# A second MLP tiled as three tiles of 768 tokens instead of four batches of 576

## The chip, the cores and the metric

The program runs on one core of a Trainium2 chip. The metric is device time in microseconds (us). Five engines work side by side, each through its own instructions in order: TensorE (PE: matmuls; PEld: loads of the stationary operand), VectorE (DVE), ScalarE (ACT), GpSimd (POOL) and SyncE (SP, which here only issues DMA transfers). They meet through semaphores.

## The reference

Three stages follow each other on 4 batches of 576 tokens with 512 features; all is float32.

```
x = attention(q, k, v)                       # 8 heads of 64, local and strided masks
h = gelu(x @ w_in); u, v = halves of h       # first MLP, with a gate that mixes tokens
x = x + (u * (w_sg @ layernorm(v) + b_sg)) @ w_out
xn = (x - mean(x)) / sqrt(var(x) + 1e-6) * g_ln      # over the 512 features
out = x + relu(xn @ w_ch1) @ w_ch2           # second MLP: 512 -> 2048 -> 512
```

Tokens are independent of each other in the last two lines, so that the second MLP can be cut anywhere along the 2304 tokens.

## The kernel before

Features lie on the partitions (4 chunks of 128), tokens along the free dimension. Each float32 product is made of three matmuls of rounded parts: the high part of one operand by high, high by low, low by high. So every operand has a high copy (ACT rounds it) and a low one (DVE or POOL subtracts the high copy from the source).

Attention and first MLP. Batches pass in periods: while batch b runs through the first MLP, attention of batch b+1 is mixed in. `last_period` has batch 3 alone: 5 groups of matmuls for v, 8 for u, 8 that mix tokens (NMIX), 8 for the output (NOUT, `add_out`). In it ACT, DVE and POOL also begin the second MLP: they round and split the first weights and build the operands of batch 0.

Layer norm before the second MLP. For a batch n and half h it takes two statistics, both means over the features: of x (numbers r = 4n, 4n+1 for the two halves) and of the centred squares (r = 4n+2, 4n+3). For each r the four chunks are added in three additions (`sum_chunk`), ACT rounds the sum (`sum_hi`), DVE or POOL makes its low part (`split_sum`, which counts `acc_lo_ready`), and PE multiplies both by a matrix of 1/512 (`statistic(r)`, two matmuls, which wait for `acc_lo_ready >= r + 1`). Then come `centre`, `squares`, and for the variance a way through memory: `copy_variance` (ACT), `store_variance`, `load_variance`, `invert_roots` and `spread_rstd` (POOL, with small DMAs), and at last `normalise_x` (DVE).

Second MLP. Its two matrices are each multiplied in a seven-product form for 2x2 blocks (FORMS = 7, products P1, P2, P6, P7, P5, P3, P4 in this order). The operands of a set of four quarters are combined by `form_t1` to `form_t4`, rounded by `form_high` (ACT) and split by `split_form` (DVE); the weights' combinations come from `sum_weights` (POOL, four additions of 128x256 for a unit) or `sum_second` (the second matrix), then `first_high`, `rest_high` (ACT), `split_first`, `split_rest` (DVE). A quarter is half the features by half a batch: two chunks of 288 tokens. The first matrix runs by tile n (one batch) and four locksteps q; the lockstep m = 4n + q has seven products of 12 matmuls, each of them 128x128 by 288 columns, in a pair of PSUM banks. A product is drained into `stage` by `copy_p1` (ACT) and `c11, u2, u3, u4_c22, c12, c21` (DVE); ACT applies `rectify`, and SP stores it (`store_hidden`). Four pairs of banks rotate (`TURNS`): a product waits until the one four turns before it is drained. The second matrix runs by tile n, product i and piece p: 28 steps of 12 matmuls for a tile; `load_hidden` brings the hidden values back into `res`, `add_residual` (POOL) and `store_y` finish.

Within the first matrix POOL and DVE also finish the layer norm of batches 2 and 3: statistic r is summed in lockstep m = r - 8 (from r = 10 at m = 2) and multiplied by PE behind P1 of the next lockstep.

POOL's order around the border is what the prediction leans on. In `last_period` it splits the gated values, then runs `sum_weights(2)` to `(5)`; in lockstep 0 of `hidden_tile` it first runs `sum_weights(6)` and `(7)`:

```python
for q in range(LOCKSTEPS):
    m = n * LOCKSTEPS + q
    r = late_sum(m)
    if m == 0:
        sum_weights(EARLY + 2)
        sum_weights(EARLY + 3)
```

Of the kernel before, what the change touches and what calls it, by code (L numbers as in the profile page):

```python
# [23 lines left out]
P = 128  # L24
# [72 lines left out]
assert S % RP == 0  # L97
LOCKSTEPS = UNITS // 2
PIECES = UNITS // 2
SETS = B + B * PIECES  # L100
STEPS2 = FORMS * PIECES
LN_BANK = 2
# [3 lines left out]
Y_QUARTER = (1, 4, 2, 3)  # L106
FREED_BY = (3, 0, 1, 2)
STAGE_AT = [tuple(range(4))]
for _m in range(B * LOCKSTEPS + B - 1):
# [11 lines left out]
LATE_FIRST = 4 * 2 + 2  # L121
LATE_STATS = 4 * B - LATE_FIRST
LATE_NORMS = range(2, B)
TURNS = {}
for _m in range(B * LOCKSTEPS + B):
    for _i in range(FORMS):
        TURNS["product", _m, _i] = len(TURNS)
        if _m < B * LOCKSTEPS:
# [7 lines left out]
def form_of(g):  # L136
    return g % FORMS if g < B * FORMS else (g - B * FORMS) % STEPS2 // PIECES


def set_of(g):  # L140
    if g < B * FORMS:
        return g // FORMS
    g -= B * FORMS
    return B + g // STEPS2 * PIECES + g % PIECES


def fill_of(e, i):
    if e < B:
        return e * FORMS + i
    e -= B  # L150
    return B * FORMS + e // PIECES * STEPS2 + i * PIECES + e % PIECES
# [23 lines left out]
def sequence_block_kernel(nc, qT, kT, vW, w_in, g1, w_sgT, b_sg, w_out, g2, w_ff, masks, eye, out):  # L175
    with ExitStack() as ctx:
# [7 lines left out]
        with ExitStack() as early:  # L184
            early_pad = sb("early_pad", [P, (B - 1) * KC * S], F32, early)
            acc_a = sb("acc_a", [P, HALF], F32, early)
            acc_hi_a = sb("acc_hi_a", [P, HALF], F32R, early)
            acc_lo_a = sb("acc_lo_a", [P, HALF], F32R, early)
            early_gap = sb("early_gap", [P, 3, HALF], F32, early)
# [62 lines left out]
        res4 = res[:].rearrange("p (b c t) -> p b c t", b=B, c=KC)  # L252
        wsg_raw_last = res4[:, 1, 0, :]
        mask_raw = res4[:, 1, 1, 0:3 * P]
        wsg_raw = res4[:, 2, :, :]
        wout_raw = res4[:, 3, :, 0:DM]
# [16 lines left out]
        with ExitStack() as norm:  # L273
# [4 lines left out]
            sq = sb("sq", [P, 3, HALF], F32, norm)  # L278
        xr = sb("xr", [P, KC, S])
        norm_memory = ((rstd_a, acc_a, acc_hi_a, acc_lo_a), (rstd, acc, acc_hi, acc_lo))  # L280
        unit_memory(2)
        xf_hi = sb("xf_hi", [P, FORMS, 2, HALF], F32R)
        xf_lo = sb("xf_lo", [P, FORMS, 2, HALF], F32R)
        for u in range(3, UNITS):
            unit_memory(u)
        stage = sb("stage", [P, 2, 4, HALF], F32)
        sq_last = sb("sq_last", [P, HALF], F32)

        x_dram = nc.dram_tensor("x_scratch", (B, P, KC * S), F32, kind="Internal").ap()
# [3 lines left out]
        hid_dram = nc.dram_tensor("hid_scratch", (B, 4, P, UNITS, HALF), F32, kind="Internal").ap()  # L293
# [63 lines left out]
        raw_in = [sem(f"raw_in{i}") for i in range(4)]  # L357
# [9 lines left out]
        def res_at(b, chunk, first, n):  # L367

            return res[:, bass.ds(b * (KC * S) + (chunk * S + first), n)]
# [9 lines left out]
        def wait_stage(engine, m, i):  # L379

            if m > B * LOCKSTEPS:
                engine.wait_ge(y_added, 4 * (m - 1 - B * LOCKSTEPS) + Y_QUARTER[FREED_BY[i]])
# [3 lines left out]
        def output_at(i):  # L386

            return xr[:, i // 2 * 2:i // 2 * 2 + 2, i % 2 * HALF:(i % 2 + 1) * HALF]

        def product_at(m, i):  # L390

            return pair_bank[TURNS["product", m, i] % NPAIRS][:, :, 0:HALF]
# [5 lines left out]
        def square_at(n, h, c):  # L398

            if n in LATE_NORMS:  # L400
                return sq[:, c, :] if c < 3 else sq_last[:]
# [8 lines left out]
        def wait_product(engine, m, i):  # L410

            if m < B * LOCKSTEPS:
                engine.wait_ge(product_ready, m * FORMS + i + 1)
            else:
                engine.wait_ge(step_ready, (m - B * LOCKSTEPS) * STEPS2 + (i + 1) * PIECES)
# [11 lines left out]
        def wait_pair(engine, turn):  # L427
# [3 lines left out]
            elif turn == 1:  # L431
                engine.wait_ge(xc_done, 2 * (LATE_NORMS[0] + 1))
# [3 lines left out]
        def half_at(n, h):  # L436

            return res4[:, n, :, h * HALF:(h + 1) * HALF]

        def quarter_at(e, i):  # L440

            if e < B:
                return res4[:, e, i // 2 * 2:i // 2 * 2 + 2, i % 2 * HALF:(i % 2 + 1) * HALF]
            j = (e - B) % PIECES
            return res4[:, i, j, :].rearrange("p (k t) -> p k t", k=2)
# [5 lines left out]
        def wait_slot(engine, g):  # L451
# [3 lines left out]
            elif g < (B + 1) * FORMS:  # L455
                engine.wait_ge(product_ready, (g // FORMS * LOCKSTEPS - 1) * FORMS + g % FORMS + 1)
            else:
                engine.wait_ge(step_ready, g - (B + 1) * FORMS + 1)

        def wait_quarter(engine, e, i):  # L460

            if e < B:
                engine.wait_ge(xn_done, 2 * (e + 1))
            else:
                engine.wait_ge(raw_in[i], 16 * ((e - B) // PIECES + 1))

        def wait_unit(engine, g):
# [4 lines left out]
            elif u <= 2:  # L472
                engine.wait_ge(group_ready, (B - 1) * len(GROUPS) + NGELU)
            elif u <= 5:
# [66 lines left out]
        def form_t3(engine, e):  # L541
# [3 lines left out]
            if e >= B:  # L545
# [24 lines left out]
        def split_form(engine, g):  # L570

            slot = g % FORMS
            engine.wait_ge(xh_ready, g + 1)
            engine.tensor_tensor(xf_lo[:, slot, :, :], form_source(g), xf_hi[:, slot, :, :].bitcast(F32),  # L574
# [55 lines left out]
        def _(sp):  # L630
# [36 lines left out]
            def save_x(b):  # L667
                sp.wait_ge(res_done, (b + 1) * NOUT + 1)
                sp.dma_start(x_dram[b], res[:, b * KC * S:(b + 1) * KC * S]).then_inc(x_saved[b], 16)

            def save_half(b, h):
                sp.wait_ge(res_done, b * NOUT + (h + 1) * KC + 1)
                sp.dma_start(x_dram[b].rearrange("p (c t) -> p c t", c=KC)[:, :, h * HALF:(h + 1) * HALF],
# [9 lines left out]
            def load_first(g):  # L683
# [3 lines left out]
                else:  # L687
                    sp.wait_ge(product_ready, ((B - 1) * LOCKSTEPS + u // 2) * FORMS + P2 + 1)
                sp.dma_start(f_raw[u][:], w_ff[g, :, 0:NFIRST * BLOCK]).then_inc(f_in[u], 16)

            def load_rest(g):
                u = g % UNITS
                if g >= UNITS:
                    sp.wait_ge(product_ready, ((B - 1) * LOCKSTEPS + u // 2 + 1) * FORMS)
# [21 lines left out]
            def load_hidden(n, i):  # L716
# [1398 lines left out]
```

## Time and profile before

| what | value |
|---|---|
| time, median of 3 runs (lowest, highest) | 658.82 us (658.79, 658.95) |
| span of the profiled execution | 657.4 us |
| PE busy, matmuls | 649.9 us, 99% |
| DVE, ACT, POOL busy | 529.6, 361.0, 247.3 us |
| DMA moved | 98.25 MB |

The span reaches from the first to the last instruction of one profiled execution; the page gives no time of its own for that execution, so the median of the runs stands for it, 1.4 us above the span. The busy time of PE counts pipelined matmuls that overlap, so that it says only that PE seldom stands still; how fast it goes is read from the distance between starts.

### The profile page before, as it was taken

The page shows a single profiled execution, that of the slowest core. Times are in us where ns is not written, and L with a number is a line of the kernel's source. Part 1 is how long each engine was busy: PE and PEld are TensorE (multiplying, and loading weights), DVE is VectorE, ACT ScalarE, POOL GpSimd, SP SyncE. Part 2 cuts the span into 40 slices and gives each one's busy share as a digit, 9 for nine tenths or more (in the row PEclk, how much of TensorE's full clock was granted, in tenths as well). Part 3 has the DMA queues.
Part 4 walks back from the last instruction along what each step waited for, and adds up shares of the span by engine and source line. Part 5 has one row for each costly group of instructions (what it writes and reads, how often), then busy time and mean ns, then how long its engine had stood idle before and what let it go on. Part 6 is the DMA issues. An engine that isn't in the chain of part 4 may idle for free.

```text
span 657.4 us, 14064 instructions
## 1 busy us (share of the span) xinstructions
PE 649.9 (99%) x5140; PEld 621.0 (94%) x5140; DVE 529.6 (81%) x1166; ACT 361.0 (55%) x903; POOL 247.3 (38%) x273
## 2 busy tenths in 40 slices
PE   8899999999999999999999999999999999999998
PEld 4689998999899999999999999999999999999998
DVE  6968866797788857997886785778999799898883
ACT  6977874678268846335663553345774344444440
POOL 1454632536163538179336456233002412113022
PEclk9999999999999999999999999999999999999999
DMA  8860008000620151127553767879943736517301
GB/s 266 295 244 3 1 3 315 1 3 2 226 109 2 34 171 35 57 81 236 185 173 110 226 231 258 297 254 337 310 140 108 270 85 243 161 57 285 92 18 55
DMA packets 49940, 98.25 MB, mean 149 GB/s; under 512 B 4689, under 2 KB 33233, under 8 KB 47313
## 3 DMA queue, kind: packets, MB, share of 16 engines
q1 hardware_dynamic: 48880, 95.85, 43.0%
q0 software_dynamic: 704, 1.21, 0.7%
q8 instruction: 41, 0.67, 0.4%
q10 hardware_dynamic: 288, 0.31, 0.1%
q14 instruction: 27, 0.21, 0.1%
HBM read 64.83 MB, written 32.52 MB: 148 GB/s over the span
## 4 chain that ended last, share of the span: by engine, by line
PE 92%; DVE 4%; DMA 2%; issue 1%; POOL 1%; SPq 1%; ACT 0%; DVEq 0%; POOLq 0%
PE pair L1994 18%; PE pair L1996 18%; PE pair L1995 18%; PE pair L1777 9%; PE pair L1779 8%; PE pair L1778 8%; PE pair L1804 3%; PE pair L1837 3%; PE pair L1819 3%; DMA k_sb<-kT_dram 2%; PE pair L1855 1%; DVE xf_lo L574 1%; DVE gt L1443 1%; PE pair L1905 0%; PE pair L1906 0%
## 5 line engine op out<-in xcount | busy, mean ns | idle before, releaser
L1994 PE MATMUL pair<-xf_hi,w_hi 128*128 128x288 f32 x896 | 265.2, 296 | 0.0
L1995 PE MATMUL pair<-xf_lo,w_hi 128*128 128x288 f32 x896 | 264.3, 295 | 0.0
L1996 PE MATMUL pair<-xf_hi,w_lo 128*128 128x288 f32 x896 | 263.4, 294 | 0.0
L1996 PEld LDWEIGHTS pair<-xf_hi,w_lo 128*128 128x128 f32 x896 | 168.8, 188 | 0.0
L1995 PEld LDWEIGHTS pair<-xf_lo,w_hi 128*128 128x128 f32 x896 | 168.2, 188 | 0.0
L1994 PEld LDWEIGHTS pair<-xf_hi,w_hi 128*128 128x128 f32 x896 | 167.9, 187 | 0.2 <-ACT stage L1271 0.2
L1180 ACT ACTIVATE xf_hi<-res 128x576 fp32r<-128x576 f32 x140 | 94.3, 683 | 90.6 <-PE pair L1996 68.9
L1631 DVE TENSOR_TENSOR stage<-pair,stage 128x576 f32<-128x576 f32 x136 | 100.8, 753 | 36.5 <-PE pair L1996 32.3
L574 DVE TENSOR_TENSOR xf_lo<-res,xf_hi 128x576 fp32r<-128x576 f32 x140 | 110.1, 798 | 12.3 <-ACT xf_hi L1180 12.1
L1054 POOL TENSOR_TENSOR xr<-xr,stage 128x576 f32<-128x576 f32 x16 | 33.6, 2099 | 167.0 <-DVE stage L1631 166.8
L1275 ACT ACTIVATE stage<-stage 128x576 f32<-128x576 f32 x64 | 43.6, 683 | 78.0 <-DVE stage L1631 78.0
L1068 ACT ACTIVATE probs<-probs,stat 96x128 f32<-96x128 f32 (+2 forms) x192 | 71.7, 377 | 4.5 <-DVE stat L1369 4.3
L908 POOL TENSOR_TENSOR gated_lo<-u_sb,gated_hi 128x288 fp32r<-128x288 f32 x32 | 31.7, 991 | 66.2 <-ACT gated_hi L1129 66.2
L1369 DVE CUSTOM_DVE_ANT_0 probs<-pair,mask_b 96x128 f32<-96x128 f32 (+2 forms) x192 | 39.6, 265 | 8.7 <-PE pair L1804 7.5
L1777 PE MATMUL pair<-gated_hi,wout_hi 128*128 128x288 f32 x128 | 39.6, 309 | 0.1
L1777 PE MATMUL pair<-wsg_hi,vn_hi 128*128 128x288 f32 x128 | 39.3, 307 | 0.0
L1778 PE MATMUL pair<-xop,win_hi 128*128 128x288 f32 x128 | 37.7, 295 | 0.0
L1779 PE MATMUL pair<-wsg_hi,vn_lo 128*128 128x288 f32 x128 | 37.7, 294 | 0.0
L1777 PE MATMUL pair<-xop,win_hi 128*128 128x288 f32 x128 | 37.7, 294 | 0.0
L1779 PE MATMUL pair<-xop,win_lo 128*128 128x288 f32 x128 | 37.7, 294 | 0.0
L1778 PE MATMUL pair<-gated_lo,wout_hi 128*128 128x288 f32 x128 | 37.7, 294 | 0.0
L1779 PE MATMUL pair<-gated_hi,wout_lo 128*128 128x288 f32 x128 | 37.7, 294 | 0.0
(147 smaller groups left out, 1282.8 us busy)
## 6 DMA issues: line engine op xcount, KB each, us to landing
hid_scratch<-stage SPq DMA_DIRECT2D x64, 288.0 KB, 3.3
res<-hid_scratch SPq DMA_DIRECT2D x16, 1152.0 KB, 7.1
w_raw<-w_ff_dram SPq DMA_DIRECT2D x16, 512.0 KB, 4.1
v_sb<-vW_dram SPq DMA_DIRECT2D x16, 384.0 KB, 6.3
xr<-x_scratch SPq DMA_DIRECT2D x16, 288.0 KB, 3.1
k_sb<-kT_dram SPq DMA_DIRECT2D x15, 304.0 KB, 6.0
q_sb<-qT_dram SPq DMA_DIRECT2D x15, 288.0 KB, 5.7
out_dram<-xr SPq DMA_DIRECT2D x15, 288.0 KB, 3.5
```

The lines of the kernel that those rows point to most:

```text
L574: engine.tensor_tensor(xf_lo[:, slot, :, :], form_source(g), xf_hi[:, slot, :, :].bitcast(F32), ALU.subtract).then_inc(xl_ready, 1)
L1068: last = act.activation(probs_at(s, j, h), probs_at(s, j, h), ACT.Exp, scale=-1.0, bias=stat_at(neg_max, s, j, h), accum_out=stat_at(row_s ...
L1180: act.activation(xf_hi[:, g % FORMS, :, :], form_source(g), ACT.Copy).then_inc(xh_ready, 1)
L1275: act.activation(stage_at(m, i), stage_at(m, i), ACT.Relu).then_inc(hid_ready, 1)
L1369: last = dve.tensor_tensor_reduce(out=probs_at(s, j, h), in0=scores_at(s, j, h, not quad), in1=mask, scale=-SCALE, scalar=3.0e38, op0=ALU.add,
L1631: dve.tensor_tensor(to, product_at(m, i), x, ALU.add).then_inc(drained, 1)
L1777: pe.matmul(dst, wh, xh, start=(start and i == 0), stop=False)
L1778: pe.matmul(dst, wh, xl, start=False, stop=False)
L1779: last = pe.matmul(dst, wl, xh, start=False, stop=(stop and i == n - 1))
L1994: pe.matmul(dst, wh, xh, start=(start and x == 0), stop=False)
L1995: pe.matmul(dst, wh, xl, start=False, stop=False)
L1996: last = pe.matmul(dst, wl, xh, start=False, stop=(stop and x == n - 1))
```

## The change

The second MLP is cut into TILES = 3 tiles of TILE = 768 tokens, without regard to the borders of batches; a quarter is two chunks of WIDE = 384 tokens, for both matrices. So the lockstep has the same 84 matmuls with 384 columns each, and there are 12 locksteps and 3 x 28 steps in place of 16 and 4 x 28. `res` is laid out by chunk and token over all batches. The hidden values come back in pieces of 768 tokens by two features' blocks, 16 loads for a tile, the last pieces into `w_raw` and a buffer `hid_last`; operands for the second matrix have six slots instead of seven, and the output has three buffers for its four quarters. The third batch's (n = 2) sums of squares move from locksteps 2 and 3 into `last_period`; those of batch 3 begin at lockstep 0 instead of 4; the layer norm of batch n+2 is finished within tile n. `centre` of batch 3 moves from locksteps 5 and 6 to 1 and 2, the second matrix's weight sums to locksteps 2 to 9. The core of the diff:

```diff
+TILES = 3
+TILE = BS // TILES
+WIDE = TILE // 2
...
 def late_sum(m):
-    return LATE_FIRST + m - 2 if 2 <= m < 2 + LATE_STATS else None
+    return LATE_FIRST + m if 0 <= m < LATE_STATS else None
...
-LATE_FIRST = 4 * 2 + 2
+LATE_FIRST = 4 * (B - 1)
+SECOND_FROM = 2
...
         def product_at(m, i):
-            return pair_bank[TURNS["product", m, i] % NPAIRS][:, :, 0:HALF]
+            return pair_bank[TURNS["product", m, i] % NPAIRS][:, :, 0:WIDE]
...
         def wait_quarter(engine, e, i):
-            if e < B:
-                engine.wait_ge(xn_done, 2 * (e + 1))
+            if e < TILES:
+                engine.wait_ge(xn_done, -(-(e * TILE + (i % 2 + 1) * WIDE) // HALF))
...
 SP, before the first lockstep
             for g in range(2, EARLY):
                 load_raw(g)
+            for g in range(2, EARLY):
                 load_first(g)
                 load_rest(g)
...
+            save_x(B - 1)
             load_raw(UNITS - 2)
...
 POOL, last_period
                 for i in range(NMIX):
                     split_gated(b, i)
+                    if i == 3:
+                        sum_chunks(pool, 4 * (b - 1) + 2)
+                    if i == 4:
+                        split_sum(pool, 4 * (b - 1) + 2)
+                sum_chunks(pool, 4 * (b - 1) + 3)
+                split_sum(pool, 4 * (b - 1) + 3)
                 for g in range(2, EARLY + 2):
                     sum_weights(g)
...
 POOL, hidden_tile
-                norm = n + 1 in LATE_NORMS
+                norm = n + 2 in LATE_NORMS
...
                         if norm and q == 0 and i == P2:
-                            store_variance(n + 1)
+                            store_variance(n + 2)
                         if norm and q == 0 and i == P7:
-                            load_variance(n + 1)
+                            load_variance(n + 2)
...
 ACT, last_period
+                    if i == 1:
+                        squares(b - 1, 0)
+                    if i == 4:
+                        sum_hi(4 * (b - 1) + 2)
+                    if i == 6:
+                        squares(b - 1, 1)
+                sum_hi(4 * (b - 1) + 3)
+                copy_variance(b - 1, 0)
+                first_high(2)
+                first_high(3)
+                copy_variance(b - 1, 1)
+                rest_high(2)
+                rest_high(3)
...
 DVE, last_period
                 for h in range(2):
                     sum_chunks(dve, r + h)
-                    if h == 0:
-                        form_t3(dve, 0)
+                    if h == 1:
+                        normalise_x(1, 0)
                     split_sum(dve, r + h)
...
-                normalise_x(1, 0)
+                form_t3(dve, 0)
...
-                    if i in (3, 6):
-                        split_first(dve, 2 if i == 3 else 3)
-                    if i in (4, 7):
-                        split_rest(dve, 2 if i == 4 else 3)
+                    if i in (5, 7):
+                        split_first(dve, 2 if i == 5 else 3)
...
 DVE, lockstep
-                if m in (1, 2):
+                if m == 0:
+                    split_rest(dve, 2)
+                if m <= 2:
                     split_rest(dve, EARLY + 2 * m - 1)
...
-                if m in (5, 6):
-                    centre(B - 1, m - 5)
+                if m in (1, 2):
+                    centre(B - 1, m - 1)
...
 PE, last_period
                 for i in range(NOUT):
                     group(b, NGELU + NMIX + i)
+                    if i in (1, 5):
+                        statistic(4 * (b - 1) + (2 if i == 1 else 3))
```

In ACT's `lockstep` the line `sum_hi(r)` stays where it was, behind `rectify(m, P5, 3)` and ahead of `rectify(m, P3, 1)`; with the new `late_sum` it acts in locksteps 0 to 3.

## Rows read from the trace of the kernel before

**Rows 1.** The page: busy time by engine, PE's and the clock's 40 slices.

```profile
PE 649.9 (99%) x5140; PEld 621.0 (94%) x5140; DVE 529.6 (81%) x1166; ACT 361.0 (55%) x903; POOL 247.3 (38%) x273
...
PE   8899999999999999999999999999999999999998
...
PEclk9999999999999999999999999999999999999999
```

**Rows 2.** Chain that ended last: start us, length us, engine, tile, line.

```profile
286.92 0.74 DVE res L1455 x2
287.76 0.37 PE pair L1777
...
390.48 0.36 PE pair L1994
654.74 0.46 DVE xr L1661
```

**Rows 3.** Timeline of PE: start us, length us, line, operation, tiles, shape.

```profile
294.15 0.29 PE L1994 MATMUL pair<-xf_hi,w_hi 128*128 128x288 f32 x1
...
399.74 0.29 PE L1994 MATMUL pair<-xf_hi,w_hi 128*128 128x288 f32 x1
...
403.74 0.29 PE L1994 MATMUL pair<-xf_hi,w_hi 128*128 128x288 f32 x1
...
654.41 0.29 PE L1996 MATMUL pair<-xf_hi,w_lo 128*128 128x288 f32 x1
```

**Rows 4.** Timeline of PE, matmuls of 512 columns.

```profile
100.26 0.40 PE L1779 MATMUL pair<-win_hi,xop 128*128 128x512 f32 x1
...
103.44 0.39 PE L1778 MATMUL pair<-win_lo,xop 128*128 128x512 f32 x1
```

**Rows 5.** Timeline of POOL: one set of weight sums, then the last gated split.

```profile
248.91 0.73 POOL L515 TENSOR_TENSOR s_raw<-w_raw 128x256 f32<-128x256 f32 x1 [0.17 <-POOL s_raw L521]
...
251.35 0.74 POOL L521 TENSOR_TENSOR s_raw<-w_raw,s_raw 128x256 f32<-128x256 f32 x1
...
286.80 0.81 POOL L908 TENSOR_TENSOR gated_lo<-u_sb,gated_hi 128x288 fp32r<-128x288 f32 x1 [0.87 <-ACT gated_hi L1129]
287.56 0.73 POOL L515 TENSOR_TENSOR s_raw<-w_raw 128x256 f32<-128x256 f32 x1
...
313.66 1.18 POOL L521 TENSOR_TENSOR s_raw<-w_raw,s_raw 128x256 f32<-128x256 f32 x1
319.98 0.80 POOL L496 TENSOR_TENSOR acc<-sq 128x288 f32<-128x288 f32 x1 [5.14 <-PE pair L1996]
```

**Rows 6.** Timeline of POOL at lockstep 4: sums, variance out and in.

```profile
344.31 0.59 POOL L927 DMA_DIRECT2D var_scratch<-rstd  x1 [0.56 <-ACT rstd L1152]
344.93 0.82 POOL L496 TENSOR_TENSOR acc<-acc,res 128x288 f32<-128x288 f32 x1
...
350.25 0.81 POOL L507 TENSOR_TENSOR acc_lo<-acc,acc_hi 128x288 fp32r<-128x288 f32 x1 [1.84 <-ACT acc_hi L1135]
```

**Rows 7.** Timeline of DVE in `last_period`.

```profile
265.41 1.48 DVE L534 TENSOR_TENSOR w_lo<-s_raw,w_hi 128x1280 fp32r<-128x1280 f32 x1
...
268.82 1.80 DVE L1480 SCALAR_TENSOR_TENSOR res<-res,g2c,rstd 128x288 f32<-128x288 f32 x4
...
284.49 0.75 DVE L574 TENSOR_TENSOR xf_lo<-res,xf_hi 128x576 fp32r<-128x576 f32 x1
```

**Rows 8.** Timeline of ACT: a rounding of weights, a sum's.

```profile
305.68 1.26 ACT L1165 ACTIVATE w_hi<-s_raw 128x1280 fp32r<-128x1280 f32 x1
...
326.79 0.43 ACT L1135 ACTIVATE acc_hi<-acc 128x288 fp32r<-128x288 f32 x1
```

**Rows 9.** DMA issues from 287 to 345: KB each, median us to landing.

```profile
w_raw<-w_ff_dram SPq DMA_DIRECT2D x6, 512.0 KB, 3.8
x_scratch<-res SPq DMA_DIRECT2D x1, 1152.0 KB, 5.4
```

**Rows 10.** Timeline of PE at the start of the program.

```profile
4.65 1.04 PE L1785 MATMUL pair<-warm 128*128 128x512 bf16 x2
...
6.69 0.82 PE L1785 MATMUL pair<-warm 128*128 128x512 bf16 x3
```

More of the change, by code:

```diff
@@ L356, in sequence_block_kernel @@
         hid_stored = [sem(f"hid_stored{i}") for i in range(4)]
-        raw_in = [sem(f"raw_in{i}") for i in range(4)]
+        raw_in = [[sem(f"raw_in{i}{j}") for j in range(2)] for i in range(4)]
         step_ready = sem("step_ready")
@@ L726, in load_x @@
+                sp.dma_start(hidden_at(i, j), hid_dram[n, i, :, 2 * j:2 * j + 2, :].rearrange("p u t -> p (u t)")
+                             ).then_inc(raw_in[i][j % 2], 16)
             def load_x(n, i):
-                sp.wait_ge(x_saved[n], 16)
-                if n == B - 2:
-                    sp.wait_ge(x_first, 16)
+                first = n * TILE + i % 2 * WIDE
+                for b in range(first // S, (first + WIDE - 1) // S + 1):
+                    sp.wait_ge(x_saved[b], 16)
+                    if b == B - 2:
+                        sp.wait_ge(x_first, 16)
@@ L738, in store_last_half @@
+                c = i // 2
+                sp.dma_start(output_at(i), x_dram[:, 2 * c:2 * c + 2, first:first + WIDE]).then_inc(xr_in[i], 16)
             def store_last_half(j):
@@ L1023, in hidden_tile @@
                     r = late_sum(m)
+                    second = m - SECOND_FROM if 0 <= m - SECOND_FROM < UNITS else None
                     if m == 0:
@@ L1026, in hidden_tile @@
                         sum_weights(EARLY + 3)
-                    if n + 1 == B and q == 2:
-                        for j in range(PIECES):
-                            form_t3(pool, B + j)
+                    if n + 1 == TILES and q == 2:
+                        for j in range(2):
+                            form_t3(pool, TILES + j)
                     for i in range(P2, FORMS):
-                        if r is not None or 8 <= m <= 12:
+                        if r is not None or second is not None:
                             wait_product(pool, m, i)
@@ L1324, in lockstep @@
                 rectify(m, P4, 2)
-                if q == 3:
+                if m in (1, 2):
+                    squares(B - 1, m - 1)
+                if q == 3 and not last:
                     form_high(following + 6)
@@ L1734, in lockstep @@
                     split_form(dve, fill + 5)
+                if q == 3 and not last:
                     split_form(dve, fill + 6)
             def output_product(n, i):
-                m = B * LOCKSTEPS + n
+                m = TILES * LOCKSTEPS + n
                 if i > P1:
                     (c11, u2, u3, u4_c22, c12, c21)[i - 1](m)
-            for n in range(B):
+            for n in range(TILES):
                 for q in range(LOCKSTEPS):
```

318 lines of the change are left out of this document (161 added, 157 removed).

## The prediction

> **What bounds the kernel now.** I read the page first: PE is busy for 649.9 of 657.4 us and its slices show nines throughout [rows 1]. The chain of what ended last agrees. From 287.76 us, where an output group of the first MLP waited some 0.4 us for a DVE addition and POOL's last gated split, it names nothing but PE until DVE's last addition [rows 2]. So from 288 us on the time is the number of matmuls by the distance between their starts. Everything else matters only if PE is made to wait for it.
>
> The distance is read from the timeline: thirty starts lie between 399.74 and 403.74 us, so 133.3 ns for 288 columns [rows 3]. A column at the higher of the two clock levels, 2.4 GHz, is 0.417 ns, and 288 of them are 120 ns: 13.3 ns are added to each matmul. With 512 columns, fourteen starts from 100.26 to 103.44 us give 227.1 ns, 13.8 ns over 213.3 [rows 4]. What is added does not shrink when the matmul is longer, so it is a price for each matmul, and fewer, wider matmuls save it. The second MLP runs from 294.15 to 654.54 us: 360.4 us for 2,688 matmuls and 6 statistics of two [rows 3].
>
> **Fewer matmuls.** 16 locksteps and 112 steps become 12 and 84: 2,016 matmuls of 384 columns. Their pitch is 160 + 13.3 = 173.3 ns (a line through both measured widths gives 173.5). 2,016 x 173.3 = 349.4 us, and four statistics in place of six, 8 x 0.133 = 1.1 us: 350.5 us against 360.4, so -9.9 us. Bounds: 11.3 to 15 ns added instead of 13.3 make this -14 to -6.5 us.
>
> The Trainium skill (TensorE: Matmul & The Clock Gate, "Back-to-back issue gap") gives N/2.4 + 2.5 ns for matmuls behind each other; that would be 122.5 and 215.8 ns, and this case's rows show 133.3 and 227.1. By that rule nothing per matmul could be saved but 672 x 2.5 ns = 1.7 us.
>
> **Last period.** DVE loses `normalise_x(1, 0)`, 1.80 us, from the crowded stretch behind 268.82 us (it goes into a gap at 245 us, where nothing waits for it) and gets `form_t3` instead. All forms grow from 576 to 768 elements; from 576 in 0.75 us and 1280 in 1.48 us an element costs 1.04 ns, so +0.20 us each [rows 7]. 0.95 + 10 x 0.20 - 1.80 = +1.15 us over the stretch, about +0.6 of it ahead of the last gated value. ACT's eight squares fall mostly into its gaps. So POOL's last gated split, over at 287.61 [rows 5], ends at about 288.2. Then come the new steps for r = 11: three additions at 0.9, ACT's rounding 0.43, POOL's split 0.81 [rows 6, 8], with the hand-overs 4.3 us. Call its end S: about 292.5, between 291.7 and 294.
>
> PE issues output groups 4 and 5 from 288.4 to 291.6, reaches `statistic(11)` and waits for S, about 1 us. Then statistic, 24 matmuls at 0.1315: the second MLP starts at S + 3.5 = 296.0 instead of 294.15, +1.85 us, of which 0.5 are the four statistic matmuls that only moved.
>
> **The new wait: POOL at lockstep 0.** Before, the sixth set of `sum_weights` ended at 314.84 us, and POOL then stood idle for 5.14 us until it was wanted for the first late statistic [rows 5]. PE needed that one behind P1 of lockstep 3. Now `late_sum(0)` is 12, and `statistic(12)` stands behind P1 of lockstep 1. It needs POOL's additions and split for r = 12, and these are queued behind all six sets, which themselves start only at S.
>
> - PE gets there at S + 3.5 + 96 x 0.1733 = S + 20.1.
> - POOL, six sets: without company a set took 3.18 us and 0.17 between sets, so 20.1 us at least; before, the six took 27.3 from 287.56 to 314.84 [rows 5]. The surplus falls where DVE works in SBUF: some 11.4 us of such work (splits and normalising chunks) then, some 6.6 now that the chunks lie ahead of S and fewer splits fall in. 7.2 x 6.6 / 11.4 = 4.2, so 24.3. The reload of `w_raw` takes 3.8 us, and now the 1152 KB store of x, 5.4 us, lies ahead of the sixth set's load [rows 9]: +0.9. I take 25.2.
> - Then additions 0.9 x 3 with the variance's store of 0.65 among them, the load's issue behind the store's landing, 0.7, and the split 0.85: 4.9 us [rows 6]. `store_variance(2)` and `load_variance(2)` are themselves moved ahead of the split.
> - Ready at S + 30.1; PE waits 10.0 us. Lowest, 20.1 + 4.6: 4.6 us. Highest, 27.3 + 0.9 + 5.2: 13.3 us.
>
> ACT waits as well: `sum_hi(12)` stands ahead of `rectify(0, P3)`, `rest_high(5)` and `copy_p1(1)`, and DVE's `split_rest(5)` behind those. ACT is released with POOL's third addition, 2.1 us before PE; its chain of 0.45 + 0.8 + 1.26 + 0.8 + 0.8 us ends some 2 us after PE restarts. P1 of lockstep 1 has to be drained only for the fourth turn after it, over 4 us on. So no second stall, by 2 us.
>
> **The clock.** After ten idle microseconds PE may come back at the lower level. Its price is bounded by the start of the program: pairs of 512 columns took 1.04 us at 4.65 us, three took 0.82 at 6.69 [rows 10], so starts about 0.41 apart and then 0.215, while the granted clock's row shows nines [rows 1]. Slow from 1.30 to some point between 5.3 and 6.7, it lost half of 4 to 5.4 us. I take 2.0 us, bounds 0 and 2.7; no idle time in this trace is long enough to show whether it falls. The Trainium skill (TensorE: Matmul & The Clock Gate, "What's actually happening") says that the lower clock is the idle state and activity releases it, which speaks for the upper part of this.
>
> **At nothing.** DVE at a tile's border (11 forms, 7 drains) has 18 x 0.95 us for 14.6 us of PE with slack either side; before it had 18 x 0.75 for 11.2, a larger share. Six operand slots are 12.5 us ahead of PE, seven were 11.2. Loads of 384 KB, 16 for a tile, are 6.3 MB in 58 us where 4.6 MB had 45. The last pieces are wanted 7 steps, 14 us, after they can be loaded. If this cover fails, each missing microsecond is paid in full. The end: last half addition and its store a third longer, +0.3.
>
> **Sum**, in us: 658.8 - 9.9 + 1.85 + 10.0 + 2.0 + 0.3 = 663.05. I lower it by 0.5, since a later S delays both and the PE wait at `statistic(11)` may be shorter: **662.5**. The terms come from an execution with a span of 657.4, 1.4 under the median; that 1.4 is kept.
>
> **Rivals.**
> - The forecast, a stall of 8 to 12 us behind P1 of lockstep 1: 659.5 to 666. Chance 0.60.
> - POOL is in time, ending on the other side: 658.8 - 9.9 + 1.85 + 0.3 = 651.1. It decides if the six sets take no more than 20.1 - 4.9 = 15.2 us. Nothing in the rows is that fast (3.18 a set alone); it needs a reading of the queues that is wrong, such as the statistic's place. 0.12.
> - POOL runs nearly alone because DVE stands still, the six sets in 20.1 to 22 us: stall 4.6 to 6, clock 1.5: 655 to 657.5, sometimes to 659. For it: DVE has few splits left while it waits. Against: rest splits of units 2, 3 and 4 still fall there. 0.14.
> - A second stall where ACT's backlog, the batch 2 variance or the loads into `w_raw` come late: 3 to 8 us more, 666 to 671. It decides if `copy_p1(1)` ends over 4 us after PE restarts, or a set waits for its reload. 0.12.
> - The weight load sets 133.3 ns, and 384 columns go at 162.5: 21.8 us less, some 642. The 512-wide rows contradict it [rows 4]. 0.02.
>
> **How the numbers follow.** About 0.2%, 1.3 us, can be told from no change. Faster: 0.12 + 0.10 of the third + 0.02 = 0.24. Same: 0.04 of it and 0.08 of the forecast's lower edge = 0.12. Slower: 0.64. The range 652 to 669 leaves out most of the second rival, the last, and the upper third of the fourth: under 0.2. The likeliest case's own range is 657 to 667.
>
> **What would show it.** PE idle before the statistic of `acc_hi`, `acc_lo` behind P1 of lockstep 1, at about 312 to 322 us, put down to POOL's `acc_lo`; POOL busy without a break from 288 to 322. Starts 173 ns apart in the second MLP, 349 us over 2,016. A first wait of about 1 us before the statistic among the output groups. Matmuls twice as far apart for a few microseconds after the long wait. ACT idle before `acc_hi` for over 10 us. Wrong if POOL has its split done by 312, if the pitch is not between 171 and 175, or if PE also waits in the second matrix.

## The result and the profile after

The changed kernel takes 671.22 us (median of 4 runs, 670.34 to 673.91) and the kernel before 658.88 us beside it on the same chip (4 runs, 658.79 to 662.59): a ratio of 1.0187, 95% interval 1.0155 to 1.0219, so slower by 12.3 us. The forecast was 662.5 us with 669 as its upper end. It had the sign and the place of the greatest loss, and was 8.7 us short.

The page of the changed kernel, to hold against [rows 1]: busy time by engine, and PE's and the granted clock's 40 slices of 16.8 us.

```profile
PE 648.1 (96%) x4468; PEld 615.8 (92%) x4468; DVE 528.9 (79%) x1076; ACT 352.6 (52%) x847; POOL 249.2 (37%) x269
...
PE   8899999999999999988499999999998999999998
...
PEclk9999999999999999999599999999999999999999
```

PE had nines from its third slice to the last but one before. Now there are two 8s, a 4 and, beside the 4, a clock of 5: one long idle time that fills most of slice 20 (319 to 336 us) and slow matmuls with it. Another dent, an 8, stands in slice 31 (504 to 521 us). How long each wait is, the list of PE's waits says: line waited for, us in total, times, longest.

```profile
PE pair L1969 <- POOL acc_lo L537: 12.8, 3, 11.1
PE pair L2043 <- DVE xf_lo L604: 2.0, 2, 1.3
```

L1969 is the first matmul of `statistic`. PE's timeline says which ones they are. It has the starts of every matmul and, in brackets, the idle time before it. These are all the waits that it names from 240 us on, with some starts that the text needs, among them the two at 449.65 and 454.85 us that give the pitch in a quiet stretch of the second MLP:

```profile
250.63 0.40 PE L1969 MATMUL pair<-acc_hi,mean_w 128*128 128x288 f32 x1 [1.11 <-DVE acc_lo L537]
...
284.45 0.40 PE L1824 MATMUL pair<-gated_hi,wout_hi 128*128 128x288 f32 x1 [0.51 <-DVE gt L1488]
289.10 0.40 PE L1969 MATMUL pair<-acc_hi,mean_w 128*128 128x288 f32 x1 [1.19 <-POOL acc_lo L537]
293.14 0.37 PE L1824 MATMUL pair<-gated_hi,wout_hi 128*128 128x288 f32 x1 [0.32 <-DVE res L1500]
297.12 0.40 PE L1969 MATMUL pair<-acc_hi,mean_w 128*128 128x288 f32 x1 [0.58 <-POOL acc_lo L537]
...
317.13 0.34 PE L2045 MATMUL pair<-xf_hi,w_lo 128*128 128x384 f32 x1
328.52 0.61 PE L1969 MATMUL pair<-acc_hi,mean_w 128*128 128x288 f32 x1 [11.05 <-POOL acc_lo L537]
...
329.17 0.52 PE L2043 MATMUL pair<-xf_hi,w_hi 128*128 128x384 f32 x1
329.49 0.52 PE L2044 MATMUL pair<-xf_lo,w_hi 128*128 128x384 f32 x1
...
449.65 0.33 PE L2043 MATMUL pair<-xf_hi,w_hi 128*128 128x384 f32 x1
...
454.85 0.33 PE L2043 MATMUL pair<-xf_hi,w_hi 128*128 128x384 f32 x1
...
508.81 0.45 PE L2043 MATMUL pair<-xf_hi,w_hi 128*128 128x384 f32 x1 [0.73 <-DVE xf_lo L604]
514.75 0.44 PE L2043 MATMUL pair<-xf_hi,w_hi 128*128 128x384 f32 x1 [1.32 <-DVE xf_lo L604]
...
668.63 0.34 PE L2045 MATMUL pair<-xf_hi,w_lo 128*128 128x384 f32 x1
```

Thirty starts in 5.20 us are 173.3 ns each, as forecast. The first matmul of the second MLP starts at 300.65 us and the last at 668.63: 368.0 us where it was 654.41 - 294.15 = 360.3 [rows 3]. The profiled execution was the longest of the four, 673.91 us with a span of 672.0, and it was 1.3 us behind the kernel before already at statistic 8 (246.35 against 245.03 us), where the profiled executions of the experiments below stand at 244.6 to 245.6 us. From statistic 8 to the first matmul of the second MLP it took 54.3 us, as in e1, e2, e3, e6 and e8, and 49.1 us in the kernel before: 5.2 us more. Its span against that of before, 14.6 us more, is made up as follows.

| stretch | before | after | difference |
|---|---|---|---|
| start of the second MLP | 294.15 | 300.65 | +6.5, of which 1.3 are this execution's own |
| first to last start in it | 360.3 | 368.0 | +7.7 |
| behind it | 3.0 | 3.4 | +0.4 |

POOL's timeline shows what PE waits for at 317 us: the end of the sum for statistic 11 (S of the prediction), the six sets (their first row, then the first row of the fifth with its wait for `w_raw`), and the sum for statistic 12.

```profile
289.01 3.99 POOL L939 TENSOR_TENSOR gated_lo<-u_sb,gated_hi 128x288 fp32r<-128x288 f32 x3
292.95 2.77 POOL L526 TENSOR_TENSOR acc<-acc,sq 128x288 f32<-128x288 f32 x3
296.28 0.79 POOL L537 TENSOR_TENSOR acc_lo<-acc,acc_hi 128x288 fp32r<-128x288 f32 x1 [0.56 <-ACT acc_hi L1174]
297.03 0.96 POOL L545 TENSOR_TENSOR s_raw<-w_raw 128x256 f32<-128x256 f32 x1
...
316.40 0.74 POOL L545 TENSOR_TENSOR s_raw<-w_raw 128x256 f32<-128x256 f32 x1 [2.42 <-DMA w_raw<-w_ff_dram]
...
323.92 0.79 POOL L526 TENSOR_TENSOR acc<-res 128x288 f32<-128x288 f32 x1
...
327.68 0.79 POOL L537 TENSOR_TENSOR acc_lo<-acc,acc_hi 128x288 fp32r<-128x288 f32 x1 [0.16 <-ACT acc_hi L1174]
```

S is at 297.07 us, the sets take until 323.96 (26.9 us), and the sum is ready at 328.47. One part of the extra lies ahead of S, on DVE. Its groups in the stretch from 262 to 292 us are line, operation, tiles, shape, count, busy us and mean ns of one; first the kernel before, then the changed kernel.

```profile
L574 DVE TENSOR_TENSOR xf_lo<-res,xf_hi 128x576 fp32r<-128x576 f32 x7 | 6.5, 927 | 0.0
```

```profile
L604 DVE TENSOR_TENSOR xf_lo<-res,xf_hi 128x768 fp32r<-128x768 f32 x6 | 7.5, 1253 | 0.0
...
L604 DVE TENSOR_TENSOR xf_lo_last<-res,xf_hi_last 128x768 fp32r<-128x768 f32 x1 | 1.6, 1558 | 0.0
```

The seven splits take 9.1 us in place of 6.5. The prediction had taken 0.95 us for one of 768 elements from one of the fastest rows of 576.

### The profile page after: what moved, and what is told of

The parts are those of the page before. It is cut to its first block, busy times and chain, and to the rows that moved or that the text cites. A ratio compares the mean times of both kernels' runs of the same rounds, so it can differ in the third digit from the quotient of the medians.

```text
span 672.0 us, 12490 instructions
## 1 busy us (share of the span) xinstructions
PE 648.1 (96%) x4468; PEld 615.8 (92%) x4468; DVE 528.9 (79%) x1076; ACT 352.6 (52%) x847; POOL 249.2 (37%) x269
## 4 chain that ended last, share of the span: by engine, by line
PE 81%; DVE 6%; POOL 5%; DMA 3%; issue 3%; ACT 2%; SPq 0%; POOLq 0%; DVEq 0%; ACTq 0%
PE pair L2043 15%; PE pair L2045 15%; PE pair L2044 15%; PE pair L1824 8%; PE pair L1826 8%; PE pair L1825 8%; PE pair L1851 3%; PE pair L1884 3%; PE pair L1866 3%; DMA hid_last<-hid_scratch 1%; POOL acc L526 1%; DVE w_lo L564 1%; PE pair L1902 1%; POOL gated_lo L939 1%; DVE xf_lo L604 1%
## 5 line engine op out<-in xcount | busy, mean ns | idle before, releaser
L2043 PE MATMUL pair<-xf_hi,w_hi 128*128 128x384 f32 x624 | 210.2, 337 | 2.1 <-DVE xf_lo L604 2.0
L2044 PE MATMUL pair<-xf_lo,w_hi 128*128 128x384 f32 x624 | 209.6, 336 | 0.0
L2045 PE MATMUL pair<-xf_hi,w_lo 128*128 128x384 f32 x624 | 209.5, 336 | 0.0
L1674 DVE TENSOR_TENSOR stage<-pair,stage 128x768 f32<-128x768 f32 x102 | 95.9, 953 | 37.4 <-PE pair L2045 36.2
L2043 PEld LDWEIGHTS pair<-xf_hi,w_hi 128*128 128x128 f32 x624 | 118.0, 189 | 3.6 <-DVE xf_lo L604 2.9
L2044 PEld LDWEIGHTS pair<-xf_lo,w_hi 128*128 128x128 f32 x624 | 118.0, 189 | 0.0
L2045 PEld LDWEIGHTS pair<-xf_hi,w_lo 128*128 128x128 f32 x624 | 118.0, 189 | 0.0
L1221 ACT ACTIVATE xf_hi<-res 128x768 fp32r<-128x768 f32 x81 | 67.9, 844 | 65.8 <-PE pair L2045 52.2
L604 DVE TENSOR_TENSOR xf_lo<-res,xf_hi 128x768 fp32r<-128x768 f32 x81 | 86.6, 1073 | 9.7 <-ACT xf_hi L1221 9.7
L1326 ACT ACTIVATE stage<-stage 128x768 f32<-128x768 f32 x48 | 40.6, 845 | 84.0 <-DVE stage L1674 83.8
```

Source lines behind the costliest of these rows:

```text
L604: engine.tensor_tensor(form_at(False, slot), form_source(g), form_at(True, slot).bitcast(F32), ALU.subtract).then_inc(xl_ready, 1)
L1221: act.activation(form_at(True, slot_of(g)), form_source(g), ACT.Copy).then_inc(xh_ready, 1)
L1326: act.activation(stage_at(m, i), stage_at(m, i), ACT.Relu).then_inc(hid_ready, 1)
L1674: dve.tensor_tensor(to, product_at(m, i), x, ALU.add).then_inc(drained, 1)
L2043: pe.matmul(dst, wh, xh, start=(start and x == 0), stop=False)
L2044: pe.matmul(dst, wh, xl, start=False, stop=False)
```

## The experiments

Three groups on three occasions; the kernel before ran beside each, with medians of 659.12, 659.33 and 659.41 us. Times are medians, and ratios are against the kernel before.

### e1_pool_first: the sum for statistic 12 ahead of the third weight sums

```diff
 POOL, last_period
                 split_sum(pool, 4 * (b - 1) + 3)
-                for g in range(2, EARLY + 2):
-                    sum_weights(g)
+                sum_weights(2)
+                store_variance(b - 1)
+                sum_weights(3)
+                sum_chunks(pool, LATE_FIRST)
+                load_variance(b - 1)
+                sum_weights(4)
+                split_sum(pool, LATE_FIRST)
+                invert_roots(b - 1)
+                sum_weights(5)
+                spread_rstd(b - 1)
 ACT: sum_hi(LATE_FIRST) moved from behind rectify(0, P5) to behind rectify(0, P2)
```

> The changed kernel with one thing moved: GpSimd sums and splits batch 3's first statistic (r = 12), and sends batch 2's variance through memory, among the early weight sums instead of behind the sixth; ScalarE's rounding of that sum stands ahead of rectify(0, P5). Nothing is left out. Theory (the queue of GpSimd made TensorE wait 11.2 us behind P1 of lockstep 1, and the clock cost 2.5 us more): no wait over 1 us there, the clock stays at its higher level, the time falls from 671.2 by 13 to 14 us to 657.5. Rival (the backlog of ScalarE and VectorE or the reload of w_raw is the true limit, so that the wait only moves to another product): it falls by less than 5 us, to above 666, and another wait of several us shows in locksteps 1 to 3.

668.64 us, ratio 1.0138 (1.0113 to 1.0162). The 11 us are gone, the time is not: only 2.6 us less, which is the rival's range. The waits of PE in it:

```profile
PE pair L2053 <- DVE res L1523: 3.7, 1, 3.7
PE pair L2053 <- ACT stage L1330: 3.0, 1, 3.0
```

Both are new, at 331.11 and 323.18 us. ACT's timeline in the same kernel leads from the second of them back to POOL:

```profile
320.43 1.27 ACT L1214 ACTIVATE w_hi<-s_raw 128x1280 fp32r<-128x1280 f32 x1 [3.90 <-POOL s_raw L551]
...
322.34 0.79 ACT L1330 ACTIVATE stage<-pair 128x768 f32<-128x768 f32 x1
```

`rest_high(5)` stands ahead of `copy_p1(1)`, waits 3.9 us for POOL's weight sums of block 5, and PE waits for the pair of banks that `copy_p1(1)` drains. The other one, at 331.11, goes through SP: DVE waited 3.86 us before its drain into `stage` at 327.64 for the store `hid_scratch<-stage`, and in SP's queue that store stands behind the raw load of block 7, which waits for the same sums of block 5. (The store itself then took 6.81 us to land.) With each wait the matmuls come 0.32 us apart. So the stall was not one instruction in the wrong place but POOL's lateness, which in these two traces reaches PE by three ways: the statistic, ACT's queue and SP's queue.

### e2_hidden_first and e3_both: the last hidden pieces loaded earlier

```diff
 SP
                     if m == TILES * LOCKSTEPS - 1:
+                        for i in (3, 2):
+                            load_hidden(0, i, PIECES - 1)
                         load_rest(2 * UNITS - 2)
...
-            for i in (3, 2):
-                load_hidden(0, i, PIECES - 1)
```

> The changed kernel with one thing moved: SyncE issues the two last pieces of hidden values (hid_last) before the last two loads of weights instead of behind them and two stores; all wait for the same product. Nothing is left out. Theory (they took 8.0 us in a crowded queue, and VectorE's operands came late, two waits of TensorE of 0.9 and 1.5 us at the start of the second matrix): they land in about 4 us, both waits go, the time falls by 2.4 us to 668.8. Rival (VectorE is the limit there, with splits of weights in a row): the pieces land sooner, the waits stay, 671.

668.25 us, ratio 1.0133 (1.0118 to 1.0148), 3 us less than the changed kernel. Both waits at the start of the second matrix are gone, and the long one is left at 10.8 us. The pieces, issued from 490.3 us on, landed in 5.0 and 5.4 us. The chain of the changed kernel had shown their cause in a single step:

```profile
495.66 8.03 DMA hid_last<-hid_scratch
```

The transfer took 8.03 us behind the weight loads, against 3.8 for a load of `w_raw` before [rows 9]. Behind it stand ACT's rounding and then DVE, almost without a break, with a form, four splits of weights and four of operands until 514.71 us, 0.04 us ahead of PE.

> The changed kernel with both moves (GpSimd's order and the last pieces ahead of the weights' loads). Theory: the savings add, 13.7 + 2.4 us, to 655.1, which would be 0.6% under the kernel before. Rival: the time freed at lockstep 1 makes later work late, 657 or more.

e3_both has the edits of e1_pool_first and e2_hidden_first: 666.51 us, ratio 1.0109 (1.0094 to 1.0124). The two new waits stay, 3.0 and 4.8 us, so they don't hang on the pieces. My 655.1 was wrong for the same reason as in e1_pool_first.

### e4_early_sums_alone: what the last period pays

The kernel before, with tiles of 576, and with nothing of the change but the third batch's sums of squares in `last_period` (the lines for them on POOL, ACT, DVE and PE as in the change, without the move of `normalise_x(1, 0)` and `form_t3`; its variance goes out and back in lockstep 4, as before).

> The kernel before, tiles of 288 columns kept, with one part of the change alone: batch 2's sums of squares and their two statistics in the last period, and what comes with it (the order of its weight rounding and splitting, batch 3's sums left at locksteps 4 to 7). Nothing is left out. In the changed kernel the second MLP began 6.5 us later than before. Theory (GpSimd's eight more operations delay the gated values and slow VectorE beside them, and the wider operand forms only add to that): the start moves by 3 us and the time rises by 2.5 to 3.5 us, to about 662. Rival (the wider forms and the moved normalise_x are the delay, the sums lie in gaps): under 1 us more, to 659.5.

663.29 us, ratio 1.0056 (1.0039 to 1.0073): +4.2 us, more than the 2.5 to 3.5 expected, and the rival's "under 1 us" is out. The waits before statistics 10 and 11:

```profile
PE pair L1938 <- POOL acc_lo L509: 1.6, 2, 1.0
```

The second MLP starts at 297.19 us, 3.0 us late, and loses another 1.1 us in two waits for drains, 0.34 at 304.08 and 0.73 at 318.11 us.

### e5_norm_gaps: normalising in DVE's gaps

```diff
 DVE, last_period
                     if h == 1:
-                        normalise_x(1, 0)
+                        dve.wait_ge(rstd_in, 32)
+                        dve.wait_ge(sq_done, 3 * KC)
+                        dve.wait_ge(xn_done, 2)
+                        normalise_chunk(1, 0, 0)
                     split_sum(dve, r + h)
...
+                normalise_chunk(1, 0, 1)
 (chunks 2 and 3 between the steps of norm_all_v)
```

> The changed kernel with one edit in the last period of the second MLP's predecessor: the first half of batch 1 is no longer normalised in one piece ahead of the low part of statistic 9's sum, where that normalising took 3.26 us and TensorE stood 1.1 us, but a chunk at a time between VectorE's other pieces. Theory: VectorE's queue is full there, and the 1.1 us before statistic 9 go, about 670 us instead of 671.2. Rival: the wait only moves to statistic 10, which waits for POOL's low part of its own sum (1.19 us), and the time stays within 0.2% of the changed kernel.

670.89 us, ratio 1.0180 (1.0165 to 1.0195), not to be told from the changed kernel. The 1.1 us wait before statistic 9 is gone, and the 10.7 us one is left; the second MLP starts at 298.17 us, 53.1 us behind statistic 8 and not 54.3. The wait before statistic 12 ends at 325.67 us, against 326.94 in e2, so that in the trace the gain of 1.2 us is passed on; the medians don't show it, and the intervals are too wide to rule it out.

### e6_dequeue and e7_gaps: all that waits for POOL behind the drains

On top of e3_both:

```diff
 ACT
-                if new:
+                if new and q == 1:
                     rest_high(EARLY + 2 * q + 1)
 (lockstep 1, behind rectify P2)
+                if m == 1:
+                    rest_high(EARLY + 1)
 DVE: split_rest(5) from the head of lockstep 1 to behind its u3
 SP: store_hidden of quarters 3, 1, 2 ahead of load_raw(7);
     load_raw, load_first, load_rest of 7 at the end of lockstep 0,
     load_raw2(0), (1) at the end of lockstep 1
```

> The changed kernel with POOL's late sum put ahead of its third weight sum and the hidden pieces loaded early (both as in the run before it), and with every instruction that waits for POOL's last four weight sums placed behind the drains of lockstep 1: ScalarE's high parts of block 5 behind its copies, VectorE's low parts of block 5 behind its gate, and on SP's queue the stores of the hidden pieces ahead of the raw loads of block 7 and after. Theory: the waits of 3.0 and 4.8 us in that run were the same lateness of POOL reaching TensorE through three other queues, so they go, and with them the matmuls at the lower clock: 666.5 - 7.8 - 1 = about 658 us. Rival: POOL's and VectorE's work beside each other is the cost by itself, a wait of some us comes up at the next statistic or gate, and the time stays over 663.

661.02 us, ratio 1.0027 (1.0011 to 1.0043). This takes 5.5 us off e3_both, 3.0 less than the 8.5 I had hoped for; waits of 1.0 (`stage`), 1.9 (`res`) and 1.75 us (statistic 13) stand in the trace. Both waits of e3_both went down, so the queues are shown to be the way, but the edits on ACT, DVE and SP were made together, and what each is worth wasn't measured. What is left of the two isn't POOL: ACT stood idle 2.72 us before its copy at 320.75 and DVE 3.93 us before its drain at 322.47, both for a store `hid_scratch<-stage` to land.

> The kernel of e6_dequeue and the edit of e5_norm_gaps together. Theory: the two touch different stretches, so the gain of e5_norm_gaps adds to it, about 1.2 us below e6_dequeue, 657 us, which would be 0.3% faster than the kernel before. Rival: no different from e6_dequeue, 658.

659.64 us, ratio 1.0001 (0.9991 to 1.0011): even with the kernel before. PE's waits:

```profile
PE pair L1992 <- POOL acc_lo L537: 3.8, 3, 2.1
...
PE pair L2066 <- ACT stage L1331: 0.6, 1, 0.6
PE pair L2066 <- DVE res L1526: 0.5, 1, 0.5
```

The median is 1.4 us below that of e6_dequeue, but this can't be put down to the edit. In five of the ten executions of e6_dequeue the mean granted clock was below full (0.995 or 0.997), with a median of 661.66 us; the other five, at 1.000, have 659.57. In e7_gaps it is five and five as well, 659.94 and 659.41 us. At the full clock the two differ by 0.16 us, so the rival holds there; the executions at the lower mean are what sets the two medians apart.

### e8_no_sums: without POOL's weight sums

The changed kernel without the weight sums of blocks 2 to 7. What they would fill is loaded, one DMA more for each block, so that PE, ACT and DVE do as much work, on other data: the second MLP's values are not those of the reference. The raw loads of these blocks go with the sums, and ACT's rounding of the rest waits for the new loads in place of the sums. (The sums left out are 24 additions of 128x256, four for each of six blocks, and not the 36 of 128x512 of the expectation.)

```diff
 SP
+                if 2 <= g < UNITS:
+                    sp.dma_start(s_raw[u][:, BLOCK:NREST * BLOCK], w_ff[g, :, 0:NSUMS * BLOCK]).then_inc(r_in[u], 16)
 SP, load_raw (the loads into w_raw that the sums would read)
                 if g >= 2:
-                    sp.wait_ge(w_sum, NSUMS * (g - 1))
...
+                    return
 POOL, sum_weights
+                if g >= 2:
+                    return
```

> The changed kernel without POOL's sums of the weight blocks 2 to 7 of the second MLP (36 additions of 128x512 and their carries): the columns that they would fill are loaded from the weights instead, one DMA more for each block, so that all engines and matmuls after it do the same amount of work on other data; the second MLP's result is not the reference's for that. Theory: POOL's queue of weight sums is what holds statistic 12 for 11 us, and with it the clock's 2.5 us, and nothing else does: 671.2 - 13.5 = about 657.7 us, with the waits before statistics 9 to 11 and at the start of the second matrix still there. Rival (second stall): ScalarE's backlog, the hidden pieces' loads or the third batch's variance hold the locksteps 1 and 2 by themselves, and it stays over 662.

658.25 us, ratio 0.9986 (0.9976 to 0.9995): 13.0 us less than the changed kernel, 13.5 expected. From 300 to 490 us the timeline names no wait of PE; what is left of its waits:

```profile
PE pair L2046 <- DVE xf_lo L604: 2.1, 2, 1.3
PE pair L1972 <- POOL acc_lo L537: 1.8, 2, 1.2
```

So POOL's queue of weight sums, with the loads that it waits for, is the whole of the loss in the first locksteps, ACT's backlog included; the sums and the reload weren't separated. The run also prices the tiles themselves: first to last start are 299.89 and 654.01 us, 354.1 us. The two waits for `xf_lo` and the slower starts right behind them are 2.8 of it; without them 351.3, which is 9.0 less than before.

### e10_stat_behind_p2 and e9_stats_later: the statistics one step later

```diff
-    return late_sum(m - 1) if i == P1 else None
+    return late_sum(m - 1) if i == P2 else None
 e9_stats_later also:
-                    if i in (1, 5):
+                    if i in (2, 6):
```

> The kernel of e7_gaps with the late statistics 12 to 15 one product later, behind product P2 of their lockstep and not P1. Theory: in e7_gaps the one long wait left is 2.06 us before statistic 13 at 331.31 to 333.71, and eleven matmuls behind it come 0.32 us apart and not 0.17, which is 1.6 us more; one product is 12 matmuls of 0.173 us, 2.1 us, so the wait goes nearly whole and the lower clock with it: 659.6 - 3.4 = 656.2 us. Rival: VectorE and ScalarE take the statistic off later, the pairs of banks come free later, and as much is lost at the next product: 659 or more.

> e10_stat_behind_p2 with statistics 10 and 11 of the last period also one group later, behind its output groups 2 and 6 and not 1 and 5. Theory: the waits before them, 1.18 and 0.58 us for POOL's low part, go, since a group is 12 matmuls of 0.133 us, 1.6 us: about 1.6 us below e10_stat_behind_p2, 654.6 us. Rival: the last period is bounded by VectorE, whose next sums and gates are only waited for a little later, and nothing is gained: 656.2.

659.29 us, ratio 1.0001 (0.9990 to 1.0012), and 659.64 us, ratio 0.9997 (0.9984 to 1.0011; one of its ten runs took 1268 us, which the ratio leaves out). Neither edit gains anything, as both rivals had it. In e10_stat_behind_p2 the wait before statistic 13 is gone and others have come:

```profile
PE pair L2066 <- ACT stage L1331: 2.2, 2, 1.1
...
PE pair L2066 <- DVE stage L1695: 1.7, 2, 1.2
```

Behind three of these four waits DVE or ACT is busy throughout: from 354.92 to 367.84 us, for one, DVE's timeline shows no wait, and PE waits 1.24 us at 367.04 for one of its drains. The first is another matter. At 320.58 us PE has waited 1.13 us for a copy of ACT, and before that copy ACT itself stood idle until a store had landed:

```profile
319.72 0.81 ACT L1331 ACTIVATE stage<-pair 128x768 f32<-128x768 f32 x1 [2.87 <-DMA hid_scratch<-stage]
```

In e9_stats_later the waits before statistics 10 and 11 are gone, and those for `gt` and `res` grow from 1.0 to 1.9 us together; the second MLP starts at 297.13, 1.1 us sooner, and its waits for `stage` come to 4.7 us. Once POOL is off the path, the drains are next: some wait for DVE and ACT, which have no slack there, and some for a store, and a wait removed for PE is paid for at one of them.

## Why the prediction was wrong, point by point

**Fewer matmuls: right in the pitch, 0.9 us too much in the sum.** 173.3 ns forecast and measured; 9.0 us saved (e8_no_sums), 9.9 forecast. The statistics cost no more than the bare pitch there (0.13 us from start to start). The rest lies in six starts of 0.27 to 0.44 us, four at 363.7 to 366.3 us and two at 491 us, 0.8 us more than the pitch, which the sum didn't have. The Trainium skill (TensorE: Matmul & The Clock Gate, "Back-to-back issue gap") would have 162.5 ns for 384 columns, 160 + 2.5; the section calls this the gap of an isolated matmul, which the prediction didn't say. The trace disagrees at this width as it did at the other two: 13.3 ns are added.

**The stall behind P1 of lockstep 1: right.** 10.0 us forecast, 11.05 measured, at 317 us, for POOL's `acc_lo`. Six sets took 26.9 us, 25.2 forecast; the reload of `w_raw` made POOL wait 2.42 us and not 0.9, before the fifth set and not the sixth. Without it they took 24.5, 24.3 forecast. Sum and split took 4.5 us, 4.9 forecast. ACT stood idle 10.82 us before `acc_hi`, and `copy_p1(1)` ended 2.3 us after PE restarted, some 2 forecast.

**The clock: right.** The windows of the changed kernel (stretch, its length, busy us and instructions by engine, granted clock, DMA share, GB/s):

```profile
300.00:317.00 17.00, 17.00 (x102) 17.00 (x101) 13.03 (x13) 7.14 (x8) 13.34 (x14) 1.00 0.75 266
317.00:328.50 11.50, 0.47 (x3) 0.15 (x1) 2.29 (x2) 1.44 (x3) 10.47 (x14) 0.67 0.28 98
328.50:334.50 6.00, 5.98 (x19) 5.98 (x20) 2.58 (x3) 3.46 (x6) 3.00 (x4) 0.50 0.70 232
```

The clock is at its lower level, 1.2 GHz, for the six microseconds behind the idle time. Seventeen matmuls came 0.32 us apart instead of 0.173: 2.5 us, 2.0 forecast. The Trainium skill (TensorE: Matmul & The Clock Gate, "What's actually happening") has the lower clock as the idle state; these rows agree, with 1.00 while PE was busy and 0.50 behind the idle time.

**The last period: the term that was mis-sized.** This is the step that failed first. +1.85 us forecast, +5.2 measured (6.5 in the profiled execution, 1.3 of them its own; 54.3 us from statistic 8 to the second MLP in six traces, 49.1 before). Four parts of the forecast were off.
- "it goes into a gap at 245 us, where nothing waits for it": PE waits there. `normalise_x(1, 0)` took 3.26 us and not 1.80, and stands ahead of the split that statistic 9 needs: 1.1 us. e5_norm_gaps and e7_gaps have it back in the trace, 53.1 us in place of 54.3.
- "+0.20 us each" for forms and splits of 768 elements: the splits took 1.30 us on average, the last three 1.56, with POOL's additions and splits running beside them. The row of 0.75 us that I scaled was one of the fastest; the group's mean before was 0.93.
- POOL's gated splits became later and longer, the last three 1.33 us each against 0.81 for the last one before [rows 5], so that S came at 297.07 and not at 292.5 (295.8 without the execution's own 1.3).
- The wait of "about 1 us" was counted once, at statistic 11. It came as four: 0.5 for the gate, 1.2 at statistic 10, 0.3 and 0.6 at statistic 11.

e4_early_sums_alone holds the early sums apart from everything else: with the old tiles they cost 4.2 us, 3.0 of them ahead of the second MLP. With the 1.2 us of the moved `normalise_x` (e5) that is 4.2 of the 5.2 us, if the two add; the other 1.0 falls to the wider forms and splits, which no run had alone.

**"So no second stall, by 2 us": true only while the first one stands.** In the changed kernel no stall follows. But ACT's and SP's queues hide behind the 11 us: take that away and 3.0 + 3.7 us come up with their own slow matmuls (e1_pool_first). Both go back to POOL's sums and their loads, as e8_no_sums shows, where neither is there.

**"At nothing": the last pieces failed, the second step that did.** They were "wanted 7 steps, 14 us, after they can be loaded". The load took 8.03 us, was issued only at 494.9 behind `store_hidden` of the last lockstep, and form, rounding and split follow it: two waits, 2.0 us, 2.7 with the slower starts right behind them. So PE did wait in the second matrix, which the prediction had named as a sign of being wrong. Six operand slots, DVE's borders and the other loads did hold in the changed kernel; in e10_stat_behind_p2 the border no longer does.

**The sum.** By medians the miss is 8.7 us. The trace has: last period +3.35, second matrix +2.7, stall +1.1, clock +0.5, slower starts at the border and at the restart behind the long wait +1.1, and the 0.5 that I had taken off for a late S that in fact only added, together 9.25. The rest, -0.55, is within the runs' spread (670.34 to 673.91). Without either of the two steps that failed, the last period or the last pieces, the time would have been inside the range. The rival "second stall" had the range of time in which the result nearly fell, 666 to 671. Of its two conditions one came true, a set that waits for its reload, but inside the one long stall; what added the time was another mechanism.

**Open.** Which of PE's waits in the last period come from DVE and POOL lengthening each other's instructions and which from the mere number of instructions wasn't separated. No version that keeps the values is faster than the kernel before by more than the measurement can tell: of the 9.0 us that wider matmuls save, 4 to 5 go back in the last period and the rest, in the best versions, in waits for drains in the first locksteps.

## What to carry to other kernels

When PE is the bound, and a step is moved earlier on a shared queue, follow not only who waits for that step but every queue that has an instruction waiting for the same engine: here removing an 11 us stall gave 2.6 us, and three other queues were reordered, together, before another 5.5 came. Cost an instruction on DVE by the mean of its group in the stretch where it will run, with the neighbours that it will have there, and not by its fastest row. An early start of a dependent computation has its own price; measured alone (e4), 4.2 us, it was nearly half of the 9.0 that the change could gain.

## What the runs showed that I had not expected

The granted clock doesn't follow from the length of the wait alone. In e7_gaps PE stood 2.06 us before statistic 13 and came back at the lower clock, with nine matmuls 0.32 us apart; in e6_dequeue it stood 1.75 us before the same statistic, and 1.94 us ten microseconds earlier, and did not. The windows of the two, e7_gaps first:

```profile
331.30:333.70 2.40, 0.35 (x2) 0.03 (x1) 2.19 (x4) 2.19 (x4) 0.89 (x2) 1.00 0.16 63
333.70:337.00 3.30, 3.29 (x11) 3.29 (x12) 3.30 (x6) 3.30 (x7) 0.00 (x0) 0.50 0.75 277
```

```profile
334.20:336.30 2.10, 0.35 (x3) 0.03 (x2) 2.10 (x2) 2.10 (x3) 1.94 (x1) 1.00 0.59 221
336.30:340.00 3.70, 3.70 (x22) 3.70 (x23) 3.70 (x6) 2.49 (x6) 0.84 (x1) 1.00 0.77 252
```

In e3_both PE came back at the higher level after 2.98 us, and only 1.4 us later four matmuls came 0.31 to 0.32 us apart. Nor does it follow from the kernel: the mean clock was below full in five of ten executions of e6_dequeue and in five of e7_gaps, and full in the others. What makes the difference wasn't tried.

And four chunks normalised on DVE took 1.80 us at one place [rows 7] and 3.26 us at another, the same instruction on the same shape. The traces show what was beside them. In the changed kernel POOL's weight sums ran all the time:

```profile
246.42 3.26 DVE L1525 SCALAR_TENSOR_TENSOR res<-res,g2c,rstd 128x288 f32<-128x288 f32 x4
```

```profile
246.60 0.94 POOL L545 TENSOR_TENSOR s_raw<-w_raw 128x256 f32<-128x256 f32 x1 [4.70 <-DVE acc L526]
...
249.44 0.82 POOL L551 TENSOR_TENSOR s_raw<-w_raw,s_raw 128x256 f32<-128x256 f32 x1
```

In the kernel before POOL had nothing to do from 263.4 to 272.8 us, around the 1.80 us at 268.82:

```profile
272.77 0.80 POOL L908 TENSOR_TENSOR gated_lo<-u_sb,gated_hi 128x288 fp32r<-128x288 f32 x1 [9.35 <-ACT gated_hi L1129]
```

No run took POOL's work away from beside this instruction with nothing else changed, so the cause is likely and not shown.
